# Turning the rectified rows of an expert layer in 32x32 blocks on VectorE instead of whole on TensorE

**Trace summary.** The page is one execution under the profiler, slowest core; times in us unless marked ns, Lnnn a source line. Parts: engine busy times, 40 slices in busy tenths (PEclk is TensorE's granted clock), DMA queues, the critical chain, the costliest instruction groups (busy, mean ns, idle before and its releaser), DMA issues.

```text
span 1028.6 us, 22629 instructions
## 1 busy us (share of the span) xinstructions
PE 932.2 (91%) x7465; PEld 862.5 (84%) x7466; DVE 563.3 (55%) x970; ACT 571.7 (56%) x1042; POOL 261.5 (25%) x274
## 2 busy tenths in 40 slices
PE   3669888898899999999999999945899999999995
PEld 1457677787799999999999999945799999999995
DVE  5788888979775656565656565564222232222221
ACT  7878878876866666666666666630222222222221
POOL 1000000000153636262626263610122122122111
PEclk9889999999999999999999999975999999999998
DMA  9756879445375747474747464757787857861010
GB/s 172 110 84 101 140 127 154 74 95 165 118 243 188 235 165 241 153 240 150 242 150 241 150 225 168 244 182 242 245 258 248 260 186 245 265 212 35 30 40 2
DMA packets 214623, 175.49 MB, mean 171 GB/s; under 512 B 155175, under 2 KB 162402, under 8 KB 214176
## 3 DMA queue, kind: packets, MB, share of 16 engines
q1 hardware_dynamic: 207472, 163.23, 57.4%
q0 software_dynamic: 3968, 10.82, 3.2%
q10 hardware_dynamic: 3120, 0.59, 0.4%
HBM read 114.79 MB, written 61.18 MB: 171 GB/s over the span
## 4 chain that ended last, share of the span: by engine, by line
PE 75%; DVE 6%; DMA 6%; issue 5%; ACT 5%; SPq 2%; ACTq 0%; DVEq 0%; POOL 0%; POOLq 0%
PE bank L1783 21%; PE bank L1772 19%; PE bank L1893 13%; PE bank L1863 12%; DMA wexp<-expert_parts 3%; PE bank L1871 3%; PE bank L1712 2%; SPq L507 1%; PE bank L1839 1%; PE bank L1652 1%; PE bank L1659 1%; PE bank L1669 1%; PE bank L1692 1%; DMA gdec<-chunk_decays 1%; DVE aT L1345 1%
## 5 line engine op out<-in xcount | busy, mean ns | idle before, releaser
L1088 ACT CAST hT_hi<-bank 128x512 fp32r<-128x512 f32 x62 | 33.3, 589 | 184.3 <-PE bank L1871 184.3
L1783 PE MATMUL bank<-wout_hi,g_lo 128*128 128x400 f32 x384 | 132.2, 344 | 2.4 <-DVE g_lo L1566 2.4
L1783 PE MATMUL bank<-wout_lo,g_hi 128*128 128x400 f32 x384 | 132.6, 345 | 0.0
L1783 PE MATMUL bank<-wout_hi,g_hi 128*128 128x400 f32 x384 | 132.5, 345 | 0.0
L707 POOL TENSOR_TENSOR ew_lo<-ew_raw,ew_hi 128x512 fp32r<-128x512 f32 x96 | 128.6, 1339 | 14.5 <-issue 6.7
L1772 PE MATMUL bank<-x_hi,win_lo 128*128 (+1 forms) x384 | 128.9, 336 | 0.0
L1772 PE MATMUL bank<-x_hi,win_hi 128*128 (+1 forms) x384 | 128.7, 335 | 0.0
L1772 PE MATMUL bank<-x_lo,win_hi 128*128 (+1 forms) x384 | 128.6, 335 | 0.0
L1893 PE MATMUL bank<-wexp,hT_hi 128*128 x496 | 126.6, 336 | 0.0
L705 POOL CAST ew_hi<-ew_raw 128x512 fp32r<-128x512 f32 x96 | 65.5, 682 | 239.2 <-DMA ew_raw<-in_moe_w 239.1
L1024 ACT ACTIVATE kr<-bank 128x384 f32<-128x384 f32 x128 | 62.9, 491 | 103.1 <-PE bank L1772 103.0
(11 more groups left out here) (213 smaller groups left out, 1894.3 us busy)
## 6 DMA issues: line engine op xcount, KB each, us to landing
wexp<-expert_parts SPq DMA_DIRECT2D x96, 512.0 KB, 4.7
ew_raw<-in_moe_w SPq DMA_DIRECT2D x96, 256.0 KB, 2.9
expert_parts<-ew_hi SPq DMA_DIRECT2D x96, 256.0 KB, 2.0
expert_parts<-ew_lo SPq DMA_DIRECT2D x96, 256.0 KB, 2.4
ar<-in_a_re SPq DMA_DIRECT2D x24, 192.0 KB, 4.5
qs<-in_q SPq DMA_DIRECT2D x24, 192.0 KB, 3.3
ks<-in_k SPq DMA_DIRECT2D x24, 192.0 KB, 4.3
vs<-in_v SPq DMA_DIRECT2D x24, 192.0 KB, 3.4
```

What stands on the lines that cost most here:

```text
L1783: last = mm(bank[4 + t][:, 0:MG], a[:, f % 2, t * P:(t + 1) * P], w[f // FQ][:, f % FQ, :], start=(f == 0 and m == 0), stop=(f == FC - 1 a ...
```

**Old kernel.**

| what | value |
|---|---|
| time, median of 3 runs | 1029.02 us (1028.55 to 1031.14) |
| the profiled execution: its own time, its span | 1030.36 us, 1028.6 us |
| PE busy over the whole span | 932.2 us (91%) |
| from 750 to 1000 us: PE busy in each 50 us, granted clock | 50.00 us, 1.00 |
| the same 50 us: DVE busy, ACT busy | 13.33 to 14.17 us, 12.73 to 14.14 us |
| ACT copy hT_hi (L1088), 128x512 from PSUM | x62, mean 589 ns |
| ACT copy sT_hi (L1083), 128x384 from PSUM | x30, mean 475 ns |
| DVE hT_lo (L1607), 128x512 | x62, mean 685 ns |
| PE waits on another engine's line, 740 to 1028 us | 1.2 us in all, once, for hT_lo (L1607) |

**Task.**

```python
# x: (3072, 384), made by a gated linear recurrence and a dense layer g = h*cos(h)
logits = x @ w_gate                      # 8 experts
e_idx = np.argmax(logits, axis=1)
...
for e in range(E):                       # w1: 8 x 384 x 1024, w2: 8 x 1024 x 384
    mask = e_idx == e
    ...
    h = np.maximum(x[mask] @ w1[e], 0.0)
    ye = h @ w2[e]
    out[mask] = gate_w[mask, None] * eom[mask, e, None] * ye
```

**Change tried.** The rectified rows are no longer transposed on TensorE. VectorE turns every 32x32 block of hrow in place of its own (hrow to hB). Then sixteen copies, each of 32 partitions by 256 elements, move the blocks to the partition group where they belong (hB to hT): ten on ScalarE, six on VectorE. hT_hi and hT_lo are split from hT in SBUF instead of from PSUM banks 5 and 6. VectorE's order changes with it: the scaling of slot s-1 comes after the block moves of slot s, and the turns of slot s+1 stand behind the low parts of slot s.

```diff
+    MOVES = [(q, b) for b in range(4) for q in range(4)]
+    BY_ACT = 10
...
+    hB = place("hB", [P, FC2, 4, BLOCK])
+    hT = place("hT", [P, FC2, 4, BLOCK])
...
+        def move_blocks(s):                      # ScalarE
+            act.wait_ge(hB_turned, 2 * s + 2)
+            wait(act, hT_copied, 2 * s)
+            for q, b in MOVES[:BY_ACT]:
+                last = nc.scalar.copy(hT[b * BLOCK:(b + 1) * BLOCK, :, q, :], hB[q * BLOCK:(q + 1) * BLOCK, :, b, :])
+            last.then_inc(hT_moved_a, 1)
+
         def high_hidden(s, hf):
-            act.wait_ge(hT_ps, 2 * s + hf + 1)
+            act.wait_ge(hT_moved_a, s + 1)
+            act.wait_ge(hT_moved_v, s + 1)
             wait(act, ffn_done, s)
             nc.scalar.copy(hT_hi[:, hf * 4:hf * 4 + 4, :].rearrange("p f t -> p (f t)"),
-                           bank[5 + hf][:, :]).then_inc(hT_high, 1)
+                           hT[:, hf * 4:hf * 4 + 4, :, :].rearrange("p f q t -> p (f q t)")).then_inc(hT_high, 1)
 
         def rectify(s, hf):
             act.wait_ge(hid, 2 * s + hf + 1)
-            wait(act, hT_ps, 2 * s)
+            wait(act, hB_turned, 2 * s - 1 + hf)
...
         def slot(s, par, before):
+            move_blocks(s)
             high_hidden(s, 0)
...
+        def turn_blocks(s, hf):                  # VectorE
+
+            dve.wait_ge(relu, 2 * s + hf + 1)
+            wait(dve, hT_moved_a, s)
+            wait(dve, hT_moved_v, s)
+            nc.vector.transpose(hB[:, hf * 4:hf * 4 + 4, :, :].rearrange("p f b t -> p (f b t)"),
+                                hrow[:, hf * 512:hf * 512 + 512]).then_inc(hB_turned, 1)
+
+        def move_blocks(s):
+            dve.wait_ge(hB_turned, 2 * s + 2)
+            wait(dve, hT_high, 2 * s)
+            wait(dve, hT_copied, 2 * s)
+            for q, b in MOVES[BY_ACT:]:
+                last = nc.vector.tensor_copy(hT[b * BLOCK:(b + 1) * BLOCK, :, q, :],
+                                             hB[q * BLOCK:(q + 1) * BLOCK, :, b, :])
+            last.then_inc(hT_moved_v, 1)
+
         def slot(s, par, before):
+            move_blocks(s)
+            if not (isinstance(s, int) and s == 0):
+                scale_rows(s - 1, 1 - par)
             if not past(s, 3):
                 indices(s + 3, 1 - par, before + 1 + par)
             for hf in range(2):
                 dve.wait_ge(hT_high, 2 * s + hf + 1)
                 nc.vector.tensor_tensor(hT_lo[:, hf * 4:hf * 4 + 4, :].rearrange("p f t -> p (f t)"),
-                                        bank[5 + hf][:, :],
+                                        hT[:, hf * 4:hf * 4 + 4, :, :].rearrange("p f q t -> p (f q t)"),
...
+            if not past(s, 1):
+                turn_blocks(s + 1, 0)
+                turn_blocks(s + 1, 1)
             if not past(s, 2):
                 low_rows(s + 2)
+
+        def scale_rows(s, par):
             wait(dve, scattered, 16 * s)
...
-        def turn_hidden(s, hf):                  # TensorE
-            pe.wait_ge(relu, 2 * s + hf + 1)
-            wait(pe, hT_copied, 2 * s - 1 + hf)
-            for f in range(4):
-                last = nc.tensor.transpose(bank[5 + hf][:, f * P:(f + 1) * P],
-                                           hrow[:, hf * 512 + f * P:hf * 512 + (f + 1) * P], ident[:, :])
-            last.then_inc(hT_ps, 1)
-
         def slot(s, par, before):
...
-            turn_hidden(s, 0)
-            turn_hidden(s, 1)
```

More of the change, by code:

```diff
@@ L366, in build @@
     relu = sem("relu")
-    hT_ps = sem("hT_ps")
+    hB_turned = sem("hB_turned")
+    hT_moved_a = sem("hT_moved_a")
+    hT_moved_v = sem("hT_moved_v")
     hT_copied = sem("hT_copied")
@@ L1622, in _ @@
         indices(2, 0, 1)
+        turn_blocks(0, 0)
+        turn_blocks(0, 1)
         slots(dve, slot)
+        scale_rows(NS - 1, (NS - 1) % 2)
     @block.tensor
```

**Outcome.** Faster: a run takes 2.2% less time than it did.

The kernel now takes 1008.0 us (median of 4 runs, 1006.33 to 1008.73) against 1030.08 us (1028.55 to 1031.65) of the kernel before in the same comparison: a ratio of 0.9782, 95% interval 0.9768 to 0.9797, or 22.1 us less. The profiled executions are 1006.33 us (span 1004.6) and 1030.36 us (span 1028.6), 24.0 us apart; the profiled one is the fastest of the four of the changed kernel, so the pair of traces shows about 2 us more than the medians do. The median of 1008.0 us lies on the upper edge of the forecast's range of 998 to 1008, and two of the four executions lie above it.

A forecast was written before the change was run, and what follows sets the result against it. The prediction took TensorE, busy at full clock from about 740 us, to bound the kernel. 29 slots of 0.99 us give 28.7, less about 1: 27.7 us saved, or 1001.3 us; it predicted 1001.5 us, range 998 to 1008.

The forecast's parts named there:

- The main cause: From about 740 us on TensorE bounds the kernel; without eight transposes a slot falls from 9.54 to about 8.55 us.
- The new chain: Turns, copies and splits for slot s+1 end near 10.9 us; TensorE wants them at 12.9, 2 us to spare.
- the forecast's slower rival: Thirty-two-partition copies cost about 0.8 us each, ScalarE needs over 10 us per slot, kernel about 1045 us; chance of slower 0.05.
- The mis-sized term: Eight transposes hold TensorE 0.99 us in each slot; 29 slots give 28.7 us saved.
- The start: Slot 0 gains nothing, its product waiting for the gather landing at 731.6; the new chain may add 0.5 us.
- The end: The gap before the last product grows from 2.04 us to about 2.6 us.
- The sum: Whole kernel: 28.7 us from 29 slots, less about 1, saves 27.7 us, giving 1001.3 us.

**Why the prediction was right, and where it was off.**

**The main cause, as forecast: TensorE has less to do and nothing else became the limit.** The forecast said that from 740 us on TensorE bounds the kernel, so the time of eight transposes per slot leaves the total. It fell by 22.1 us (ratio 0.9782). With eight transposes of a constant put back, which nobody reads and which wait for nothing, and all the rest of the change kept, the kernel took 1032.02 us against 1030.64 of the kernel before, a ratio of 1.001 (0.9996 to 1.0023). So the new order on VectorE and the reads from SBUF in place of PSUM brought nothing that can be measured. In the middle of the stage (750 to 950 us) TensorE was busy in all 50 us of each 50 us stretch before and after, and a slot went from 9.53 to 8.65 us.

**The new chain stays ahead, as forecast.** Expected were 0.65 us for one turn of 128x512, 0.36 to 0.4 us for one copy on ScalarE, and about 2 us of reserve before TensorE needs the low part. Measured were 0.707 us, 0.404 us (ten in 4.15), and 1.8 us. With fourteen of the sixteen copies left out a slot took 8.62 us, so the copies cost TensorE almost nothing. With fifteen of them on ScalarE instead of ten a round through the helpers took 9.44 us and set the pace, and the kernel took 1034.87 us (one execution). So the forecast's slower rival, copies of 0.8 us that make ScalarE the limit, has a real mechanism, and what kept it away was the price of a copy, 0.40 us. Its time of 1045 us doesn't follow from its own terms, though: ten copies of 0.8 us and the 2.9 us that ScalarE has besides are 10.9 us, which over 29 slots gives some 1069 us.

**The mis-sized term: 0.99 us per slot, measured 0.89.** The forecast read the distance from the first weight load of the transposes to the first weight load behind them, 0.99 us, and multiplied it by 29. Such a distance was taken for TensorE's time; here it is too long by about 0.12 us, because the matmuls behind make some of it up. The rows of the kernel before show it:

```profile
852.26 0.19 PEld L1863 LDWEIGHTS bank<-wexp,sT_lo 128*128 128x128 f32 x1
852.50 0.41 PEld L1863 LDWEIGHTS bank<-wexp,sT_hi 128*128 128x128 f32 x2
852.96 1.02 PEld L1871 LDWEIGHTS bank<-ident,hrow 128*128 128x128 f32 x8
853.95 0.19 PEld L1863 LDWEIGHTS bank<-wexp,sT_lo 128*128 128x128 f32 x1
854.06 0.42 PEld L1863 LDWEIGHTS bank<-wexp,sT_hi 128*128 128x128 f32 x2
```

The two loads behind the transposes start 0.11 us apart (853.95 to 854.06); the same pair ahead of them starts 0.24 us apart (852.26 to 852.50). The distance between the same marks one slot apart is 9.53 us before and 8.65 after. The chain of waits of the kernel before had nearly the right number ready, 0.87 us for the eight transposes:

```profile
738.92 0.87 PE bank L1871 x8
739.79 2.09 PE bank L1863 x9
```

From the product of slot 0 to that of slot 28, 24.9 us were saved where 28 times 0.99 would be 27.7: 2.8 us too much.

**The start was better than forecast, in part by luck.** Forecast was a loss of 0.5 us, because the product of slot 0 waits for the gather of slot 2's rows. Found was a gain of 0.99 us, 15.05 us instead of 16.04 from the first hidden matmul to that product. Of this, 0.30 us is the hidden product of slot 0 (18 matmuls), which took 6.49 us instead of 6.79; it took 5.86 to 6.87 us in the six traces of this case, since the granted clock rises from 0.50 to 1.00 within it, sooner or later. The rest came with the gather: its rows were taken up 4.9 us after its issue (725.48 to 730.41) instead of 6.1 (725.58 to 731.64). The product of slot 0 then waited for its hT_lo alone: ten copies from 725.93 to 730.09, the first high part to 730.74, the first low part to 731.46, the product at 731.61. The next gather now stands 3.3 us behind this one instead of 1.3, because its index follows the block moves on VectorE. That distance alone doesn't explain the faster gather: it was 3.3 us too in the run with the transposes put back and in the one with the last gap filled, and there the rows were taken up 5.5 and 6.0 us after the issue. Why it varies stays open.

**The end was worse than forecast.** Forecast was a gap before the last product of 2.6 us instead of 2.0. It was 3.0 us of waiting for hT_lo, since ScalarE's ten copies, 4.15 us long, begin only after the last turn. And the forecast left out what the gap does: the last product took 6.04 us instead of 4.45, with the granted clock at 0.56 for 3.9 us of it, although TensorE worked again from 989.42 us on. With 22 transposes of a constant, which nobody reads, put into the gap (one execution), the clock stayed at 1.00 and the product took 4.49 us. In the kernel before, the real transposes of the last slot stood in that place and left 1.2 us of waiting. With eight transposes of a constant put back there, the wait was 2.1 us and the product took 4.45. The Trainium skill (TensorE: Matmul & The Clock Gate, section "Why this matters for your kernels") says that a long enough idle gap between bursts of matmuls puts the array back to half clock. The trace agrees for this gap, and adds that the fall came 1.2 us after the work had begun again.

**The sum.** In the pair of traces the stage became 24.2 us shorter where the terms of the forecast give 27.7: 2.8 us from the slots, some 0.5 us from the last gap, 1.6 us from the clock, less 1.5 us that the start did better. The medians differ by 22.1 us and not 24.2, because the profiled execution was the fastest of its four, and the kernel before came out 1.06 us higher in this comparison than where the forecast started (1030.08 against 1029.02). These last 3 us are spread between executions: the stage begins between 715.0 and 719.4 us in the traces, in kernels whose work up to there is the same. What causes that spread stays open. The measured 1008.0 us is 6.7 us above the forecast sum of 1001.3 and just touches the upper end of the range. The direction and the mechanism were right by reasoning; that the number still fell inside the range is in part luck, since the better start hid 1.5 us of the error.

**What to carry to other kernels.**

Where one engine is busy all the time at its full clock, moving work off it is worth its net time in that engine's stream, even at a price of several times as much on engines with room, as long as the new path still ends before it is needed: here 0.89 us of TensorE per slot were bought with 7.2 us of ScalarE and VectorE (ten copies of 0.404, six of 0.287, two turns of 0.707). Take the net time from the chain of waits or from the same mark one round apart, not from the distance between the neighbours' starts, and add up the new round through all engines (turn, copies, high, low) to see how far it is from the limit. At the end of the pipeline the same chain lies open: look there for the gap, and for what the gap does to the clock.

**What the runs showed of the hardware that was not expected.**

- Eight fp32 128x128 transposes cost TensorE 0.87 to 0.89 us, 0.11 us each, when they stand between other matmuls. The Trainium skill (VectorE: DVE Perf Modes, section "The three transpose paths") gives 390 ns for a bf16 tile on TensorE and 311 ns on VectorE, and says that VectorE turns 32x32 blocks only. The second half agrees with this case, where sixteen copies have to follow the turns of a slot. The two times, for one bf16 tile each, come out the other way round in the fp32 stream of this kernel: VectorE took 707 ns for four tiles, or 177 ns each, more than TensorE's 111, and the copies come on top.
- TensorE's granted clock fell after a wait of 3.0 us before the last product, but only 1.2 us into the next work, and stayed low for 3.9 us. With fifteen copies on ScalarE that wait was 5.0 us, and the clock was low (0.57 over the first 1.1 us) as soon as the product began. After waits of 1.72 us (most copies left out) and 2.1 us (transposes put back) in the same place it didn't fall. The length of the wait doesn't settle it alone: before the first product the clock fell to 0.50 behind waits of 1.96 us (most copies left out) and 2.09 us (fifteen copies on ScalarE), and stayed at 1.00 behind one of 2.11 us (last gap filled). What else decides stays open. In the middle of the stage with fifteen copies on ScalarE, TensorE waited 11.6 us in 24 waits, 0.5 us each, and the granted clock was 1.00.
- A copy of 32 partitions by 256 elements cost ScalarE 0.404 us and VectorE 0.287 us.
